# A gated scan with two routed layers: the scan stage in another order, squares on ScalarE

## The diff under test

- **ScalarE** takes the squares (`ACT.Square`) and GpSimd keeps only the stores. A chunk is done in two halves of a load each: tanh, tanh, exp for both channel halves, and then the two squares (`half`). The root is behind both.
- **TensorE** turns all four units first, and then the previous chunk's rows. These come by channel half, in groups of three tiles (3, 3, 2 of half 0, then of half 1): six groups with a bank each instead of eight tiles. A group of half 0 needs only the first scan.
- **VectorE** runs the first scan before the gates, bounds both channel halves in one instruction (two of 1,024 columns instead of four of 512), and copies rows and logits of a group in one instruction of 408 columns (272 for two tiles). The logits of both halves are added once per chunk, from the copied rows. A copy frees the bank by itself.
- **The stores** are by channel half: 1,024 pieces of 512 bytes each, from a buffer (`w2room`) whose rows are 136 wide, where before they were 512 rows of 1,024 bytes.
- **The constants** are made before the first gate.

```diff
-        rowbuf = w2st[:, :, :].rearrange("p (b t) d -> p b t d", b=2)
+        rowbuf = w2room[:, 0:CHUNK * HB * RW].rearrange("p (t h c) -> p t h c", h=HB, c=RW)
...
+        def row_groups(tiles):
+
+            return [(hf, t, min(3, tiles - t)) for hf in range(HB) for t in range(0, tiles, 3)]
+
+        GROUPS = len(row_groups(CHUNK))
...
                     if i == 1:
-                        for j in range(2):
-                            sp.wait_ge(rows_stored[j], 16 * sum(len(loads(t)) > j for t in tiles_of))
+                        sp.wait_ge(logits_made, NS)
+                        for hf in range(HB):
+                            sp.wait_ge(rows_stored[hf], 16 * NS)
...
-            def store_rows(s, j, n):
-                pool.wait_ge(row_copied, CHUNK * s + LOAD * j + n)
-                pool.dma_start(h_rows[ds(s * CW + j * LW, n * P), :].rearrange("(t p) d -> p t d", p=P),
-                               rowbuf[:, j, 0:n, :]).then_inc(rows_stored[j], 16)
+            def store_rows(s, tiles):
+                for hf in range(HB):
+                    pool.wait_ge(row_copied, GROUPS * s + GROUPS // HB * (hf + 1) + 2)
+                    pool.dma_start(h_rows[ds(s * CW, tiles * P), hf * P:(hf + 1) * P].rearrange(
+                        "(t p) c -> p t c", p=P), rowbuf[:, 0:tiles, hf, 0:P]).then_inc(rows_stored[hf], 16)
...
+                for hf in range(HB):
+                    act.wait_ge(decay_done, u(hf) + 1)
+                    act.activation(q_sb[:, par, hf, c0:c0 + w], a_sb[:, par, hf, c0:c0 + w], ACT.Square
+                                   ).then_inc(square_done, 1)
...
+            def rows_and_logits(s, tiles, first, last):
+
+                for g, (hf, t0, n) in enumerate(row_groups(tiles)[first:last], first):
+                    pe.wait_ge(row_copied, GROUPS * s + g + 1)
+                    pe.wait_ge(scan_done, 2 * s + 3 + hf)
+                    for t in range(n):
+                        mm = pe.matmul(bank(6 + g % 2)[:, t * RW:(t + 1) * RW],
+                                       h_sb[:, hf, (t0 + t) * P:(t0 + t + 1) * P], turn_gate[:, hf, :],
                                        start=True, stop=True)
                     mm.then_inc(row_T, 1)
...
+                for j, n in loads(tiles):
+                    for hf in range(HB):
+                        turn_inputs(s, j, n, hf)
+                if not (isinstance(s, int) and s == 0):
+                    rows_and_logits(s - 1, CHUNK, 0, GROUPS)
...
+            later_constants()
+
...
+            def copy_rows(s, tiles, first, last):
+                for g, (hf, t0, n) in enumerate(row_groups(tiles)[first:last], first):
+                    dve.wait_ge(row_T, GROUPS * s + g + 1)
+                    if t0 == 0 and not (isinstance(s, int) and s == 0):
+                        dve.wait_ge(logits_made, s)
+                        dve.wait_ge(rows_stored[hf], 16 * s)
+                    dve.tensor_copy(rowbuf[:, t0:t0 + n, hf, :],
+                                    bank(6 + g % 2)[:, 0:n * RW].rearrange("p (t c) -> p t c", c=RW)
+                                    ).then_inc(row_copied, 1)
...
+                    scan_half(s - 1, 1 - par, CHUNK, 0)
                 for hf in range(HB):
+                    gate(s, par, j0, n0, hf)
                 if earlier:
+                    scan_half(s - 1, 1 - par, CHUNK, 1)
+                for hf in range(HB):
+                    gate(s, par, j1, n1, hf)
+                bound(s, par, j0, n0)
+                if earlier:
+                    copy_rows(s - 1, CHUNK, 0, 1)
+                bound(s, par, j1, n1)
+                if earlier:
+                    copy_rows(s - 1, CHUNK, 1, GROUPS)
+                    logits(s - 1, CHUNK)
```

More of the change, by code:

```diff
@@ L632, in stage @@
                 for j, n in loads(tiles):
-                    for hf in range(HB):
-                        unit(s, par, j, n, hf)
+                    half(s, par, j, n)
                 w = tiles * P
-                act.wait_ge(q_done, units_before(s) + HB * len(loads(tiles)))
+                act.wait_ge(q_done, 2 * (s + 1))
                 act.activation(q_sb[:, par, :, 0:w], q_sb[:, par, :, 0:w], ACT.Sqrt, scale=-0.25
@@ L808, in stage @@
             def stage(s, par, tiles):
-                units = [(j, n, hf) for j, n in loads(tiles) for hf in range(HB)]
-                earlier = not (isinstance(s, int) and s == 0)
-                for k, unit in enumerate(units):
-                    turn_inputs(s, *unit)
-                    if earlier and k == max(len(units) - 2, HB - 1):
-                        rows_and_logits(s - 1, 0, LOAD)
-                if earlier:
-                    rows_and_logits(s - 1, LOAD, CHUNK)
+                for j, n in loads(tiles):
+                    for hf in range(HB):
+                        turn_inputs(s, j, n, hf)
+                if not (isinstance(s, int) and s == 0):
+                    rows_and_logits(s - 1, CHUNK, 0, GROUPS)
             chunks(pe, stage)
-            rows_and_logits(NS - 1, 0, tiles_of[-1])
+            rows_and_logits(NS - 1, tiles_of[-1], 0, GROUPS)
             def turn_keys(src, b):
@@ L833, in turn_mine @@
                 return mm
-            ones4 = onesb[:, :].unsqueeze(1).to_broadcast([P, 4, P])
-            def keep_busy(products, b=4):
-                for _ in range(products):
-                    pe.matmul(bank(b).rearrange("p (k c) -> p k c", k=4), onesb[:, :], ones4, start=True, stop=True)
             keep_busy(8)
@@ L1189, in scan_half, with logits @@
                                        ).then_inc(scan_done, 1)
-            def copy_rows(s, first, last):
-                for t in range(first, last):
-                    tt = CHUNK * s + t
-                    j = t // LOAD
-                    dve.wait_ge(row_T, tt + 1)
-                    if t % LOAD == 0 and not (isinstance(s, int) and s == 0):
-                        dve.wait_ge(rows_stored[j], 16 * s)
-                    both = bank(6 + t % 2)[:, 0:HB * (P + E)].rearrange("p (h c) -> p h c", h=HB)
-                    dve.tensor_copy(rowbuf[:, j, t % LOAD, :].rearrange("p (h c) -> p h c", h=HB),
-                                    both[:, :, 0:P]).then_inc(row_copied, 1)
-                    dve.tensor_reduce(L[:, ds(tt, 1), :].rearrange("p o e -> p (o e)"),
-                                      both[:, :, P:P + E].rearrange("p h e -> p e h"), AX.X, ALU.add
-                                      ).then_inc(row_free, 1)
+            def copy_rows(s, tiles, first, last):
[7 more added lines that the diff above has]
+                                    ).then_inc(row_copied, 1)
+            def logits(s, tiles):
+                dve.wait_ge(row_copied, GROUPS * (s + 1) + 2)
+                dve.tensor_tensor(L[:, ds(CHUNK * s, tiles), :], rowbuf[:, 0:tiles, 0, P:RW], rowbuf[:, 0:tiles, 1, P:RW],
+                                  ALU.add).then_inc(logits_made, 1)
             def stage(s, par, tiles):
-                units = [(j, n, hf) for j, n in loads(tiles) for hf in range(HB)]
+                (j0, n0), (j1, n1) = loads(tiles)
                 earlier = not (isinstance(s, int) and s == 0)
```

89 lines of the change are left out of this document (32 added, 57 removed).

## What the kernel has to compute

```python
a_base = 1.0 / (1.0 + np.exp(-a_param))
sig_r = 1.0 / (1.0 + np.exp(-r_gate))
sig_i = 1.0 / (1.0 + np.exp(-i_gate))
log_a = c * sig_r * np.log(np.clip(a_base, 1e-06, 1.0 - 1e-06))[None, None, :]
a_t = np.exp(log_a)
norm = np.sqrt(np.maximum(1.0 - a_t * a_t, 1e-06))
x_gated = norm * sig_i * x
for t in range(S):
    h = a_t[:, t] * h + x_gated[:, t]
    y[:, t] = h
...
logits = x @ w_gate          # x is y, one row per token; the first layer
```

## Baseline

| what | value |
|---|---|
| median of 3 runs | 1427.37 us (1426.54 to 1428.54) |
| the profiled execution | 1427.51 us, span 1425.9 us |
| busy: PE, DVE, ACT, POOL | 1269.4, 830.0, 719.3, 462.8 us |
| first scan input (L1169) starts | 29.43 us |
| last scan input starts | 213.50 us |
| first reduction of the routing (L1251) starts | 227.76 us |
| mean granted TensorE clock of the run | 0.92 |

### Its profile

One profiled execution on the slowest core, in us unless ns is written; L12 is line 12 of the kernel. 1 busy time (PEld: TensorE's weight loads), 2 busy tenths in 40 slices (PEclk: granted clock), 3 DMA queues, 4 the chain that ended last, 5 costly groups with the idle time before them and its releaser, 6 DMA issues. The chain is left out here.

```text
span 1425.9 us, 28367 instructions
## 1 busy us (share of the span) xinstructions
PE 1269.4 (89%) x9349; PEld 1186.7 (83%) x9351; DVE 830.0 (58%) x2239; ACT 719.3 (50%) x1323; POOL 462.8 (32%) x581
## 2 busy tenths in 40 slices
PE   4665656897699999999999999599999999999997
PEld 3655655685399999999999999399999999999996
DVE  5778777777756656665666666344355345335332
ACT  5545643465156766666676666144344344334332
POOL 2345340000144444444444444122222222223222
PEclk8778786656899999999999999799999999999999
DMA  6557643120122222232212221533123232111111
GB/s 221 183 180 227 197 146 100 60 89 31 36 72 91 73 70 73 75 104 74 76 68 75 75 74 43 151 104 102 44 73 102 68 103 86 60 44 39 44 44 44
DMA packets 81201, 129.14 MB, mean 91 GB/s; under 512 B 7974, under 2 KB 63919, under 8 KB 81104
## 3 DMA queue, kind: packets, MB, share of 16 engines
q1 hardware_dynamic: 61360, 73.04, 15.8%
q0 software_dynamic: 18656, 53.81, 11.8%
q10 hardware_dynamic: 1088, 1.06, 0.3%
HBM read 94.61 MB, written 35.10 MB: 91 GB/s over the span
## 5 line engine op out<-in xcount | busy, mean ns | idle before, releaser
L976 PE MATMUL ps<-xTh,w1h 128*128 128x256 f32 x1312 | 375.9, 286 | 4.2 <-issue 2.7
L980 PE MATMUL ps<-xTl,w1h 128*128 128x256 f32 x1312 | 372.4, 284 | 0.2 <-DVE xTl L1517 0.2
L977 PE MATMUL ps<-xTh,w1l 128*128 128x256 f32 x1312 | 372.1, 284 | 0.0
L1586 DVE SCALAR_TENSOR_TENSOR hidl<-ps,hidh 128x512 fp32r<-128x512 f32 x328 | 225.9, 691 | 226.7 <-ACT hidh L696 224.5
L696 ACT ACTIVATE hidh<-ps 128x512 fp32r<-128x512 f32 x328 | 195.3, 595 | 249.4 <-PE ps L980 249.4
L976 PEld LDWEIGHTS ps<-xTh,w1h 128*128 128x128 f32 x1312 | 251.9, 192 | 5.3 <-issue 3.1
L977 PEld LDWEIGHTS ps<-xTh,w1l 128*128 128x128 f32 x1312 | 252.3, 192 | 1.7
L980 PEld LDWEIGHTS ps<-xTl,w1h 128*128 128x128 f32 x1312 | 252.3, 192 | 0.6 <-DVE xTl L1517 0.4
L1013 PE MATMUL ps<-w2hl,hidh 128*128 128x512 f32 x672 | 239.0, 399 | 0.0
L997 PE MATMUL ps<-w2hl,hidh 128*128 128x264 f32 x640 | 185.1, 289 | 0.0
L999 PE MATMUL ps<-w2hl,hidl 128*128 128x264 f32 x640 | 182.1, 284 | 0.0
(11 more groups left out here) (281 smaller groups left out, 2281.8 us busy)
## 6 DMA issues: line engine op xcount, KB each, us to landing
w1st<-in_moe_w_dram SPq DMA_DIRECT2D x20, 1024.0 KB, 5.2
w2st<-in_moe_w_dram SPq DMA_DIRECT2D x19, 1024.0 KB, 5.4
xrow<-y_rows POOLq DMA_DIRECT2D x44, 258.0 KB, 3.1
arena<-in_r_gate_dram SPq DMA_DIRECT2D x19, 512.0 KB, 4.3
arena<-in_i_gate_dram SPq DMA_DIRECT2D x19, 512.0 KB, 5.5
arena<-in_x_dram SPq DMA_DIRECT2D x19, 512.0 KB, 6.3
h_rows<-w2st POOLq DMA_DIRECT2D x19, 512.0 KB, 3.7
out_dram<-yout,oi POOLq DMA_INDIRECT x86
```

What stands on the lines that cost most here:

```text
L976: pe.matmul(o, wh, xTh[:, hf, :], start=(hf == 0), stop=False)
L977: pe.matmul(o, wl, xTh[:, hf, :], start=False, stop=False)
L980: mm = pe.matmul(o, wh, xTl[:, hf, :], start=False, stop=(hf == HB - 1))
L1586: dve.scalar_tensor_tensor(out=hidl[:, 2 * fp:2 * fp + 2, :].rearrange("p c t -> p (c t)"), in0=bank(fp), scalar=0.0, in1=hidh[:, 2 * fp:2 ...
```

## On the chip

Run time went down by 3.7%.

| | before | after | ratio |
|---|---|---|---|
| median, 4 runs each, same chip | 1427.57 us | 1374.57 us (1373.04 to 1378.48) | 0.9633 [0.9612, 0.9654] |
| profiled execution: span | 1425.9 us | 1373.0 us | |
| first scan input | 29.43 | 24.99 | |
| last scan input | 213.50 | 163.10 | |
| a stage, mean of nine | 20.45 | 15.35 | |

The kernel is faster by 53.0 us; 57.6 were forecast (1370, range 1358 to 1391). Behind the first reduction the two executions take the same, 1198.1 and 1197.5 us. So 52.2 of the 52.9 us between the two spans arose in the scan stage, and so did the miss: the first reduction came at 175.54 where the sum had 169.9.

What follows compares the result with a forecast made beforehand. No engine is full; each stage is a ring of waits. Start 24.9, nine stages of 14.9, less 0.3, plus end 11.2 make 169.9 against 227.76 us, 57.9 less: 1370 us, range 1358 to 1391.

Steps and rivals of the forecast that it cites:

- The signs: Profile checks: scan inputs 14.9 us apart, ScalarE's longest idle under 2, VectorE above 85% busy, squares 0.6, scans 2.34.
- one ring: Scan stage: ScalarE idles 8.83 us for its fourth unit, which TensorE turns behind rows that wait on scans and VectorE's copies.
- The stage without a low clock: Scan stage with TensorE at the high clock throughout: VectorE needs 14.0 us; also a rival, 1361.5 us, chance 0.1.
- the handoff: TensorE to VectorE at row copies: some 0.4 us, from a 0.95 us wait taken to hold two products, 0.54.
- Rival 1: TensorE's clock stays low in the scan stages: 16.7 us a stage, 1386 us in all, chance 0.2.
- The clock: TensorE in the scan stage, half high and half low: VectorE 14.5 us, plus 0.4 for late transposes holding back ScalarE.
- The squares: Scan stage: GpSimd squares lock against two-input VectorE instructions; without that rule 15.3 us a stage, 3 us more in all.
- I take the lower end: Stores in 512-byte pieces cost no more per byte: DMA 13.1 us a stage, from a span of 13.1 to 16.6.
- Rival 2: Small store pieces make DMA the bound: 16.6 us a stage at twice the price, 1385 us, chance 0.17.
- rival 4: Stores become the ring and the kernel gets slower: at four times their price 23.6 us a stage, 1448 us, chance 0.03.
- Start: Before the stages: constants moved ahead of the first gate, first scan input at 24.9 us, 4.5 us less.
- End: Last scan input to the routing's first reduction: 11.2 us instead of 14.26, 3 us less.

Runs made afterwards that it cites:

- experiment 4: Kernel before with only TensorE's order changed, all four units turned ahead of all eight tiles of rows: 1422.76 us, 0.998, 19.88 us a stage.
- experiment 7: Changed kernel with ten unused products on TensorE in its idle gap ahead of the third unit's x: 1379.73 us, 0.9674, 15.68 us a stage.
- experiment 1: Changed kernel with the four squares back on GpSimd: 1390.34 us, ratio 0.9755, 17.06 us a stage.
- experiment 2: Kernel before with only the squares moved to ScalarE, each behind its unit's exp: 1410.21 us, 0.9888, 18.66 us a stage.
- experiment 10: Changed kernel with the second bound behind the second copy and the logits' sum behind the next scan input: 1367.17 us, 0.9588, 14.36 us a stage.
- experiment 6: Changed kernel with the constants back behind the bounds of stage 0: 1376.78 us, 0.9659, first scan input at 29.00 us.

## Afterwards

### Why the prediction came out as it did

**The mechanism was right.** ScalarE's wait ahead of its fourth unit went, VectorE and ScalarE became nearly full, and the forecast 134 us for nine stages came as 138.1. The signs hold: VectorE 89% busy, ScalarE's longest idle 1.56, a mean scan of 2.34, squares of 0.63 (two in 1.15), a DMA share of 0.80 where 0.85 was named. It named one ring only, though. It was enough for the sum, because every engine was added up anew; it would have failed for an edit to TensorE alone, as experiment 4 shows.

**A stage: 14.9 forecast, 15.35 measured.** Two errors of opposite sign stand in it, so that the total came nearer than its terms.

The stage without a low clock was put at 14.0 and took 15.17. The step that failed is "Products at the low clock take 0.27 each (8 in 2.18)": 8 is a count of records, and a product leaves two. In the kernel before there are four rows of 8 records in a stage for 16 products, and here the 16 products of a stage leave 32. With six records for a group of three, the forecast's own formula gives 0.4 + 0.81 − 0.36 = 0.85 for group 3 where it had 0.45; 0.78 was measured. At the low clock it gives 0.4 + 1.62 − 0.36 = 1.66, and experiment 7 has such a copy:

```profile
118.18 0.58 DVE L1203 COPY w2room<-ps 128x408 f32<-128x408 f32 x1 [1.54 <-PE ps L817]
```

So the handoff itself was about right, 0.33 and 0.28 by these two, but by luck: the 0.95 us wait from which 0.4 was worked out holds four records, 1.08 at 0.27 each, and leaves nothing for it when read that way. TensorE's own sum mends with it: 48 transposes of 0.1175 and 32 records of 0.135 are 10.0 us, and 10.00 was busy in the stage at 1.00, where the forecast had 7.8. Rival 1 was priced too low by the same count: with all at the low clock TensorE alone needs 48 × 0.235 + 32 × 0.27 = 19.9 us a stage and not 15.6, so 16.7 was no bound for that case; the forecast held because the clock was 0.90. Where expectations of mine quoted above put the surplus down to a dearer handoff, this count is the better reading: it explains both clocks with one number.

The 1.17 us by parts, from the timeline of DVE above:

| part | forecast | measured | difference |
|---|---|---|---|
| scan input, mask, wait for it | 2.34 | 2.62 (117.55 to 120.17) | +0.28 |
| two scans, four gates, two bounds, copy 0 | 8.65 | 8.57 (120.17 to 128.74) | −0.08 |
| five copies | 2.21 | 2.35 (0.93 and some 1.42 of the 1.85) | +0.14 |
| wait for group 3 | 0.45 | 0.78 | +0.33 |
| waits for groups 4 and 5 | 0.1 | 0.43 (rest of the 1.85) | +0.33 |
| sum of logits | 0.25 | 0.42 (132.30 to 132.72) | +0.17 |

The first scan now stands right behind the mask and waits for its result; before, a gate stood between them. That wait was overlooked, and it is 0.28 of this stage. In the three stages without a mask the scan starts 2.33 us behind the scan input.

The clock was put at 0.9 us a stage, half the time low. The six stages with a mask take 15.52 in the mean, 0.35 more than the one at 1.00, so it cost at most that, at a mean of 0.90; and in two of the six 0.3 of it is time that the profile calls issue, where a pass of the loop ends. (15.17 and 0.35, less 0.17 for the three stages without a mask, are the 15.35.) The reason given, that TensorE's gaps stay, was sound; how often they bring the clock down was a guess. That TensorE idled less because its work was larger than I had counted may be part of it; no run tested this.

**The squares.** The term was mis-sized. "Without it I would carry 2.48 for the second scan and 0.2 more for a bound: 15.3 a stage" priced the locks from a stage in which a gate followed the mask. Against that 0.4 a stage, experiments 1 and 2 put the part at 16 us, 1.7 to 1.8 a stage. The kernel before had shown it in the mean of its stages, where I had read one. By line on DVE, 20 to 210 us:

```profile
L1187 DVE TENSOR_TENSOR_SCAN arena<-arena 128x1024 f32<-128x1024 f32 x18 | 45.1, 2505 | 0.0
...
L1162 DVE TENSOR_SCALAR arena<-arena 128x512 f32<-128x512 f32 x35 | 24.1, 709 | 8.6 <-POOL arena L472 8.6
```

With 2.34 and 0.42 as the times beside no square, that is 13 us of stretching, nearly 1.5 a stage. The bound was stretched as well, an instruction with one input tile. The rule of the Trainium skill, SBUF — State Buffer, section on the two separate sides, names besides two inputs a second kind that takes the lock, an instruction in a two-port mode. The bound fits that kind: it grows by 0.28 us from 512 to 1,024 columns (0.41 to 0.69), 0.55 ns a column, where the scan input takes 1.02. No run shows the mode itself. I had read only the first kind into the sum. For the mask, of two columns, no run shows which kind it is.

**DMA.** "I take the lower end" was right, 51.5 us per MB against 52.9, and rivals 2 and 4 had nothing to stand on: over the nine stages TensorE waited once for a load, 0.20 us. Rival 2 is near all the same: in experiment 10 a stage of 13.73 us ran at a DMA share of 1.00. The rule of the Trainium skill, DMA: Bandwidth & Descriptors, section on small descriptors, puts three beats on each packet; the estimate from it of about 9% more for 512-byte pieces did not show in engine time. The packets were 3.6 KB before and after, so the rule itself is not put to the test.

**Start.** 24.9 forecast, 24.99 measured, partly by luck: the constants took 6.5 us (7.77 to 14.24) and not 8.3, so the first gate came at 14.47 and not 16.2, but ScalarE, which sets this end, was not affected. The 8.3 held the squares too: before, two of the constants' steps ran beside a GpSimd square and took 1.06 and 1.19 us, where they now take 0.23 and 0.37, and that is 1.65 of the 1.8. In experiment 6, at the old place but without squares on GpSimd, they take 6.5. Timeline of all engines:

```profile
14.47 0.69 DVE L1157 SCALAR_TENSOR_TENSOR arena<-arena,ps 128x512 f32<-128x512 f32 x1 [0.23 <-DVE place L1145]
...
24.99 2.29 DVE L1172 TENSOR_TENSOR arena<-arena 128x2048 f32<-128x2048 f32 x1 [2.53 <-ACT arena L641]
```

**End.** 11.2 forecast, 12.44 measured. Timeline of DVE:

```profile
170.49 0.79 DVE L1200 COPY w2room<-ps 128x408 f32<-128x408 f32 x2 [0.78 <-PE ps L814]
172.77 1.48 DVE L1200 COPY w2room<-ps 128x408 f32<-128x408 f32 x3 [1.49 <-PE ps L814]
```

The same count of records: TensorE had been idle for 4.94 us and then needed 3.51 for 14 records, 0.25 each, nearly the low clock's 0.27. The wait of 1.49 is of the size of that in experiment 7.

**The parts of the 53 us.** Each taken back from the changed kernel by itself: squares 16, grouping 7, constants 2 to 4, and TensorE's order 49. They don't add up, since with TensorE's old order the new one of VectorE holds six copies behind a late gate. From the side of the kernel before, the squares give 16 and TensorE's order 3. What the orders of VectorE and GpSimd give alone was not tried, nor TensorE's order together with the squares on ScalarE in the kernel before, so how the second ring divides between VectorE's order and the squares stays open.

### What to carry to other kernels

When a long wait names one engine, look for a second ring of about the same length before pricing its removal: undo the change on one queue, then on another, and see whether each alone takes the gain. Count an operation's records against the source before dividing a busy time by them. Where two engines pass two buffers to and fro, put independent work of the waiting engine exactly at the handover (one moved bound gave 5 to 6 us here). A small stream of work can go to an engine that is not the end, but look first whether it holds up the one that is: four squares a stage on GpSimd cost 16 us, a mask of two columns there gained no more than the noise. Read the mean of an instruction over all stages, not its time in one, before pricing what stretches it.

### What the runs showed of the hardware that was not expected

- A square on GpSimd stretches short VectorE instructions most in proportion: the mask of two columns went from 0.22 to 1.01 us, a bound 0.69 to 1.03 in the mean, and a scan 2.34 to 2.61 in the mean of both (2.94 beside a square, 2.34 beside none).
- Filling one idle gap of TensorE raised its granted clock over nine stages only from 0.90 to 0.93; the slow spell moved to the next products (3.66 for 2.36 us), where it cost more.
- Stores in pieces of 512 bytes took 51.5 us of engine time per MB, no more than those of 1 KB (52.9).
- ScalarE squares 512 columns in 0.63 us beside exponentials (two in 1.15), with no table load between the two.
- A float32 product with 136 moving columns leaves two records in the profile (32 for 16 products), a transpose of 128 one.
